# Where VectorE sums the two halves of a weighed chunk: order within a slot of a fused attention and two-layer kernel

## The diff under test

Within VectorE's slot the call of sum_rows moves from between row_tops and the mask to behind low_probs. Its instructions and waits are the same; no other engine's program changes.

```diff
@@ VectorE's loop over the slots
                     mask(s - 1)
                 if s < TILES:
                     row_tops(s)
-                c = chunk_weighed(s - 1)
-                if c is not None and c >= WHOLE_CHUNKS:
-                    sum_rows(c)
                 if WHOLE_TILES <= s - 1 < TILES:
                     mask(s - 1)
                 if s < TILES:
@@
                     invert(s - 1)
                 if WHOLE_TILES <= s - LAG < TILES:
                     low_probs(s - LAG)
+                c = chunk_weighed(s - 1)
+                if c is not None and c >= WHOLE_CHUNKS:
+                    sum_rows(c)
                 if s in LOW_X_AT:
                     low_x(*LOW_X_AT[s])
```

## What the kernel has to compute

```python
def _attn_ref(q, k, v, tau):                  # 4 batches, 8 heads, 576 rows, head size 64
    scores = (1 / np.sqrt(64)) * np.matmul(q, k.transpose(0, 1, 3, 2))
    thresh = np.max(scores, axis=-1, keepdims=True) - tau
    scores = np.where(scores >= thresh, scores, -1000000000.0)
    attn = np.exp(scores - np.max(scores, axis=-1, keepdims=True))
    attn = attn / (np.sum(attn, axis=-1, keepdims=True) + 1e-09)
    return np.matmul(attn, v)

def reference(...):
    x = attention output as (2304, 512)
    h = x @ w_in; x = np.maximum(h, 0.0) ** 2 @ w_out           # 512 -> 2048 -> 512
    h = x @ w2_in; sp = np.log1p(np.exp(np.minimum(h, 20.0)))   # h itself above 20
    return (h * np.tanh(sp)) @ w2_out
```

## Baseline

| what | value |
|---|---|
| time, median of three (range) | 1140.54 us (1139.99 to 1141.46) |
| the profiled execution's own time | 1141.58 us |
| its span | 1139.8 us |
| PE busy | 1103.7 us (97%) |
| DVE busy | 766.0 us (67%) |
| ACT busy | 643.9 us (56%) |
| POOL busy | 587.4 us (52%) |
| granted TensorE clock | 1.00 in every stretch |
| PE busy of the 200 us from 400 to 600 us | 197.68 us |
| DVE busy in the same 200 us | 131.07 us |
| VectorE's additions o_sum (L810) | 48, 416 to 483 ns each, 125.3 to 586.0 us |
| DVE idle just before them, for ScalarE's o_low | 51.4 us, 48 times |
| low parts pt_lo (L802) | 108, median 805 ns |

### One profiled run, no edit

The page is one execution under the profiler, slowest core; times in us unless marked ns, Lnnn a source line. Parts: engine busy times, 40 slices in busy tenths (PEclk is TensorE's granted clock), DMA queues, the critical chain, the costliest instruction groups (busy, mean ns, idle before and its releaser), DMA issues.

```text
span 1139.8 us, 21020 instructions
## 1 busy us (share of the span) xinstructions
PE 1103.7 (97%) x7472; PEld 1037.7 (91%) x7472; DVE 766.0 (67%) x1977; ACT 643.9 (56%) x1230; POOL 587.4 (52%) x657
## 2 busy tenths in 40 slices
PE   5989899999999999999999999999999999999998
PEld 4777899999999999999999999988999999999997
DVE  5777677677677677776731014688787877878775
ACT  5777665656566565656543325555555555555554
POOL 5887887675866677676644446422222222222222
PEclk9999999999999999999999999999999999999999
DMA  5453322122222212121010203320101001010000
GB/s 145 128 157 104 105 63 70 51 62 74 58 54 59 61 49 79 44 70 52 21 51 10 93 2 125 116 84 1 56 1 56 1 1 56 1 56 1 29 1 28
DMA packets 72969, 64.81 MB, mean 57 GB/s; under 512 B 26016, under 2 KB 58272, under 8 KB 72864
## 3 DMA queue, kind: packets, MB, share of 16 engines
q1 hardware_dynamic: 67952, 58.45, 17.9%
q10 hardware_dynamic: 4912, 5.01, 1.3%
HBM read 49.28 MB, written 13.63 MB: 55 GB/s over the span
## 4 chain that ended last, share of the span: by engine, by line
PE 83%; DVE 7%; ACT 4%; issue 2%; DMA 2%; POOL 1%; SPq 0%; POOLq 0%; ACTq 0%; DVEq 0%
PE acc L131 8%; PE acc L132 8%; PE acc L133 8%; PE hidden L131 7%; PE hidden L133 6%; PE hidden L132 6%; PE pT L949 6%; PE outs L978 3%; PE outs L979 3%; PE scores L133 3%; PE scores L131 3%; PE scores L132 3%; PE pT L131 3%; PE pT L133 3%; PE pT L132 3%; PE scores L938 3%
## 5 line engine op out<-in xcount | busy, mean ns | idle before, releaser
L541 POOL TENSOR_TENSOR g_lo<-g,g_hi 128x384 fp32r<-128x384 f32 x96 | 97.7, 1017 | 305.9 <-ACT g_hi L572 305.9
L515 POOL TENSOR_SCALAR probs<-probs,inv_sum,flat 128x576 f32<-128x576 f32 x144 | 120.6, 839 | 126.6 <-DVE inv_sum L795 126.1
L131 PE MATMUL hidden<-x_hi,w_hi 128*128 128x256 f32 x576 | 170.9, 297 | 2.9 <-DVE x_lo L820 1.6
L131 PE MATMUL acc<-g_hi,w_hi 128*128 128x256 f32 x576 | 163.9, 285 | 0.2 <-POOL g_lo L536 0.2
L132 PE MATMUL acc<-g_lo,w_hi 128*128 128x256 f32 x576 | 162.9, 283 | 0.0
L133 PE MATMUL acc<-g_hi,w_lo 128*128 128x256 f32 x576 | 162.7, 283 | 0.0
L133 PE MATMUL hidden<-x_hi,w_lo 128*128 128x256 f32 x576 | 162.6, 282 | 0.0
L132 PE MATMUL hidden<-x_lo,w_hi 128*128 128x256 f32 x576 | 162.4, 282 | 0.0
L759 DVE TENSOR_SCALAR_CACHE_REDUCE s_neg<-scores 128x576 f32<-128x576 f32 x126 | 95.0, 754 | 70.1 <-PE scores L939 70.1
L531 POOL TENSOR_TENSOR rg<-rg 128x256 f32<-128x256 f32 x144 | 102.7, 713 | 75.7 <-ACT rg L646 74.8
L572 ACT ACTIVATE pt_hi<-pT 128x640 fp32r<-128x640 f32 x108 | 76.2, 705 | 69.0 <-PE pT L949 65.3
(11 more groups left out here) (116 smaller groups left out, 3082.0 us busy)
## 6 DMA issues: line engine op xcount, KB each, us to landing
k_raw<-kT SPq DMA_DIRECT2D x64, 144.0 KB, 2.9
q_raw<-qT SPq DMA_DIRECT2D x62, 144.0 KB, 3.0
y<-w_in SPq DMA_DIRECT2D x26, 256.0 KB, 2.7
y<-w_out SPq DMA_DIRECT2D x26, 256.0 KB, 3.0
x<-y ACTq DMA_DIRECT2D x9, 512.0 KB, 2.9
x_raw<-x SPq DMA_DIRECT2D x6, 768.0 KB, 5.0
out<-y SPq DMA_DIRECT2D x18, 256.0 KB, 2.4
v_raw<-v SPq DMA_DIRECT2D x32, 128.0 KB, 2.6
```

Source lines behind the costliest of these rows:

```text
L131: pe.matmul(out, a_hi, b_hi, start=first, stop=False, **flags)
L515: pool.tensor_scalar(probs[:, t, :], probs[:, t, :], inv_sum[:, t:t + 1], flat[:, t:t + 1], ALU.mult, ALU.add).then_inc(probs_ready, 1)
L541: pool.tensor_tensor(g2_lo[:, k % GRING, :], g2[:, k % 2, :], g2_hi[:, k % GRING, :].bitcast(F32), ALU.subtract).then_inc(g2_split, 1)
```

## Forecast, written ahead of the run

TensorE was taken to bound the attention's part. A gain of 0.12 us over 12 pairs, 1.4 us, was taken as 1.5 us: 1140.5 - 1.5 = 1139.0 us, range 1136.6 to 1140.6 us.

## Timing with the edit

The edit hardly moved the run time (-0.33%).

The changed kernel takes 1137.63 us in the median of 14 runs, beside 1141.62 us for the kernel before in 14 runs of its own; the ratio is 0.9967, 95% interval 0.9958 to 0.9976. By the ratio it is some 3.8 us faster, by the two medians 4.0 us.

The account below looks back on a forecast made before the run.

Parts of the forecast that it names:

- no difference beyond 0.2%: Whole kernel: time within 0.2% of the kernel before, chance 0.73; faster by more 0.22, slower 0.05.
- the main chain: VectorE masks during the wait for o_low, so pt_lo starts 0.7 us earlier, more than TensorE's 0.43 us wait.
- one slot per pair: Slot lacking a second product: TensorE's transposes wait for pt_lo, 12 waits of 0.43 us, 4.9 us in total.
- The second place: Transposes behind the slot without a first product: the prediction had no term there, counting only listed waits.
- What is given back to the relu: First product behind the transposes: held by the relu, it moves only 0.12 us, 1.4 us over 12 pairs.
- the 0.14 us from the relu's listed end to the product: Relu ending at 128.92 released a product at 129.06; so the one at 325.07 moves to about 324.95.
- The first slot with a product, near 127 us: Slot near 127 us: its product is already held by the relu, so it gives nothing.
- The last pair: Last pair of heads: counted like the others among the 12 pairs, 0.12 us at the product.
- The two rivals: Fast: whole 0.43 us returns 12 times, 1135.5 us, chance 0.22; slow: late row maximum delays transposes, 1143.5 us, 0.05.

## Looking back

### Why the prediction had the main mechanism right and the gain less than half as large as measured

The measured time, 1137.63 us, 0.33% under the kernel before (interval 0.24 to 0.42%), lies inside the forecast range of 1136.6 to 1140.6 us. The forecast was 1139.0 us, 1.5 us faster, with "no difference beyond 0.2%" as the likeliest outcome, at 0.73. The direction and the main chain were right. That likeliest outcome was wrong, and the gain of 3.8 us was two and a half times the one forecast. It lies in the range because the range was wide: from the 1140.5 us that the prediction started from, the measured ratio gives 1136.8 us, near its edge.

**The main cause.** In the kernel before, VectorE's addition of the two halves (the sum) stood waiting for ScalarE's copy o_low, with a mask behind it whose inputs were ready. The low part pt_lo, behind the mask, came about 0.7 us late, and TensorE's transposes, which need it before they overwrite the PSUM tile, were held by it once per pair of heads: by 0.43 us as the profile lists it, by 0.60 us in truth. With the sum moved these waits are gone, and a pair takes 38.80 instead of 39.10 us. With the sums placed ahead of pt_lo but behind the mask the kernel took 1135.78 us, ratio 0.9961, with the same period of 38.80 us: the sum, with its wait, cost time ahead of the mask and none behind it. The Trainium skill, Perfetto Trace Analysis, section "Optimization Strategy", says to find the gaps on the limiting engine and follow each back to what updates the semaphore that it waits on. By that rule the trace agrees: here the wait named pt_lo, and what made pt_lo late stood further ahead in VectorE's queue, in front of the mask.

**Which moves counted.** The prediction put the whole gain in one slot per pair. With the sum moved for the first of the four chunks of each pair alone the kernel took 1137.79 us, ratio 0.9976, and the period fell by 0.20 us; with the other three chunks' sums moved alone it took 1140.09 us, ratio 0.9992, the waits at the transposes all stayed, and the period fell by 0.10 us. So the slot was right, and it holds two thirds of the gain.

**The sum of the prediction against the trace.** The prediction added up 0.12 us in each of 12 pairs, 1.4 us, and took 1.5 us. From the first o_low to the last, TensorE gained 4.1 us: 1.7 us at the predicted place in nine pairs, 0.13 us in the second pair, some 0.5 us in the last, some 0.5 us behind the first, and 1.3 us at a second place. The prediction also took the listed 4.9 us of waits for twelve of 0.43 us, which would be 5.2 us. They are eleven of 0.42 or 0.43 us and one of 0.20 us; the twelfth pair is the first, at 127.74 us. The four steps that missed, the largest first:

**The second place: missed.** The prediction counted only waits that the profile lists. One more set of transposes in each pair but the last was held by pt_lo, behind the slot without a first product: they began 0.20 us behind the start of the last scores before, and 0.14 us after. No wait is listed, since the listed end of the last scores (316.13 + 0.29 = 316.42) lies behind the transposes' start (316.33). With what follows by the next transposes it is 0.10 us in most pairs and 1.3 us in all, and the kernel that moves only the other three chunks' sums gains just that: 0.10 us a pair and 1.3 us from the first o_low to the last.

**What is given back to the relu: right in kind, mis-sized.** The prediction said that the first product behind the transposes would then be held by the relu and could move by only 0.12 us. It was held by the relu: the transposes moved 0.60 us, 0.38 to 0.39 us were lost again, and ten waits for the relu appeared. With the relu put ahead of ScalarE's copy of the values in the changed kernel the period fell by another 0.36 us to 38.44 us; the same move on the kernel before gave 1140.03 us, ratio 0.9998, nothing. But in nine pairs the product moved by 0.21 us, not 0.12 us. The mis-sized term is the 0.14 us from the relu's listed end to the product, taken from one occurrence at 129 us. It is 0.14 us once more in the changed kernel:

```profile
165.07 0.37 ACT L646 ACTIVATE rg<-hidden 128x256 f32<-128x256 f32 x1
...
165.58 0.36 PE L131 MATMUL hidden<-x_hi,w_hi 128*128 128x256 f32 x1 [0.25 <-ACT rg L646]
```

In the nine later waits it is 0.05 to 0.06 us, as at 320.74 behind a relu that ended at 320.69. The missing 0.09 us over nine pairs are about 0.8 us at the product, of which 0.02 us a pair are lost right behind it.

**The first slot with a product, near 127 us: right for the product, wrong for what follows.** The prediction had it give nothing, the relu holding it already. The product didn't move there. But GpSimd, which normalises behind the mask, was some 0.35 us ahead with its later work, and a second product at 134.87 us that had waited 0.21 us for GpSimd's g_lo no longer did; TensorE gained 0.37 us at its first matmul and 0.48 us by the next.

**The last pair: taken for one like the others.** There nothing holds the product behind the transposes. They moved 0.59 us, and 0.13 us were lost at the next ones, which waited for pt_lo 0.20 us before and 0.35 us after: 0.46 us gained in place of 0.12.

**The two rivals.** That the whole 0.43 us comes back twelve times, 1135.5 us, fell with the ten waits for the relu. That VectorE's late sum delays the next row maximum and makes the kernel slower fell with the timeline. The sum of the first chunk ends at 320.00 and the row maximum starts at 320.06, the scores' listed end being 320.03; against ScalarE's copy pt_hi, whose start moved by 4.12 us, that is 0.17 us earlier than in the kernel before (324.35 there), not later.

**Not settled.** Why the relu releases the product after 0.14 us in two waits and after 0.05 us in the others. The two lie in the first block of tokens, where TensorE's program has one more wait, for the split weights, ahead of the one for the relu; no run was made that takes it away.

### What to carry to other kernels

Behind an instruction that waits for another engine, everything of the same queue waits too: put it behind the work whose inputs are ready, above all where that work ends in something the limiting engine needs. Moving it just past the ready work was enough here; it didn't have to go last. Before such a gain is counted in full, take from the trace what the limiting engine needs next: here 0.38 to 0.39 of the 0.60 us gained at the transposes was caught by the second-latest input, the relu, and moving that one first, which had been worth nothing alone, gave 0.36 us a pair more. And look for places that list no wait: compare the distance between the starts of two operations with that of the same two where nothing holds them.

### What the runs showed of the hardware

TensorE's listed wait is smaller than the time lost. In the kernel before, the transposes began 324.58 - 323.85 = 0.73 us after the start of the last scores, where they follow them at 0.13 us when nothing holds them: 0.60 us lost, listed as 0.43 us, since the listed duration of the scores, 0.29 us, runs 0.16 us past the point where the next matmul begins when nothing holds it. The Trainium skill, TensorE: Matmul & The Clock Gate, section "Step-by-step: what each phase is for", has the drain of a matmul overlap with the next one's fill, so that a row of them is spaced by the columns alone. By that the trace agrees in kind: matmuls of 288 columns listed at 0.29 us each start 0.13 us apart.

The first 125 us fall into two groups in the seven traces, about 2 us apart, whatever the kernel: the first o_low stands at 124.85, 124.85, 124.91 and 125.01 us in four traces and at 122.52, 122.68 and 122.98 us in three. Between the traces before and after, most of it comes in two steps of some 0.77 us, at scores (79.85 and 104.65 us) where TensorE waits 0.78 us for VectorE's masked probs in the one and not in the other; why was not tested. Two profiled executions should therefore be compared from a common event on, here by the period of a pair.
